# Two-layer expert kernel: ScalarE's order at the seam of the layers, a second PSUM bank for the short token tile, and the place of the last first product

## The diff under test

Three things change in layer 2. On ScalarE, the copy of layer 1's last output tile and the first step (abs) of group 1's softplus now stand ahead of the high term of group 0, behind group 0's ln; before, both stood behind that high term. The short tile's first product goes to bank P26 for even groups and to bank P57 for odd ones, instead of always to P26, and TensorE's wait for the banks before a first product is put differently: after a full tile's group it waits for the first step of that group's `combine` only, and after a short tile's group for the whole `combine` of the group before that one. On TensorE, the first product of group 39 now stands directly behind that of group 38, ahead of the second product of group 36; before, it stood behind the second product of group 36.

```diff
-            def softplus_exp(n):
+            def softplus_abs(n):
                 w = 2 * width(n // PP)
                 a.wait_ge(h2_done, n + 1)
                 if n:
                     a.wait_ge(log_ready, n)
                 nc.scalar.activation(sp_u[:, 0:w], h2[:, n % 2, 0:w], ACT.Abs).then_inc(abs_ready, 1)
+
+            def softplus_exp(n):
+                w = 2 * width(n // PP)
                 a.wait_ge(abs_ready, n + 1)
                 nc.scalar.activation(sp_u[:, 0:w], sp_u[:, 0:w], ACT.Exp, scale=-1.0).then_inc(exp_ready, 1)
...
             def group(n):
                 k, i = n // PP, n % PP
+                if n != 1:
+                    softplus_abs(n)
                 softplus_exp(n)
                 if n == 0:
                     first_term(1)
                 softplus_ln(n)
+                if n == 0:
+                    output_copy(a, TILES - 1)
+                    softplus_abs(1)
                 if i == 1 and 1 <= k <= FIRST2:
                     output_copy2(k - 1)
...
-            group(0)
-            output_copy(a, TILES - 1)
-            for n in range(1, GROUPS2):
+            for n in range(GROUPS2):
                 group(n)
...
                 if not double(n // PP):
                     dve.wait_ge(p34_ready, n + 1)
-                    nc.vector.tensor_copy(h[:, 0], P26[:, 0:NB2]).then_inc(c1_done, 1)
-                    nc.vector.tensor_copy(h[:, 1], P26[:, NB2:2 * NB2]).then_inc(h2_done, 1)
+                    bank = (P26, P57)[n % 2]
+                    nc.vector.tensor_copy(h[:, 0], bank[:, 0:NB2]).then_inc(c1_done, 1)
+                    nc.vector.tensor_copy(h[:, 1], bank[:, NB2:2 * NB2]).then_inc(h2_done, 1)
                     return
...
                 else:
-                    pe.wait_ge(c1_done, n)
-                    if not double((n - 1) // PP) or not double(k):
-                        pe.wait_ge(h2_done, n)
+                    if double((n - 1) // PP):
+                        pe.wait_ge(c1_done, n)
+                    else:
+                        pe.wait_ge(h2_done, n - 1)
                 if not double(k):
                     for f in range(2):
                         for c in range(2):
-                            to = P26[:, NB2 * f:NB2 * f + NB2]
+                            to = (P26, P57)[n % 2][:, NB2 * f:NB2 * f + NB2]
...
             for n in range(GROUPS2):
-                if n + 2 < GROUPS2:
+                if n + 3 < GROUPS2:
                     hidden_in2(n + 2)
+                if n + 4 == GROUPS2:
+                    hidden_in2(n + 3)
                 hidden_out2(n)
```

## The computation

```python
def _moe_ref(x, w_in, w_out):            # layer 1
    h = np.maximum(x @ w_in, 0.0)
    return h * h @ w_out

def _moe2_ref(x, w_in, w_out):           # layer 2
    h = x @ w_in
    g = np.maximum(h, 0.0) + np.log1p(np.exp(-np.abs(h)))
    return g @ w_out
# n_tokens, d_model, d_ff = 2304, 512, 2048; all in fp32
```

## Baseline

| what | value |
|---|---|
| median of 3 runs | 887.7 us (885.62 to 889.67) |
| profiled execution, its own time | 888.14 us |
| its span | 885.2 us |
| mean granted TensorE clock | 0.996 |
| TensorE matmul busy | 871.2 us (98%) |
| VectorE busy | 645.0 us (73%) |
| ScalarE busy | 519.0 us (59%) |
| GpSimd busy | 381.8 us (43%) |
| chain that ended last | 90% TensorE |

### Profiler output for the unedited kernel

One profiled execution on the slowest core, in us unless ns is written; L12 is line 12 of the kernel. 1 busy time (PEld: TensorE's weight loads), 2 busy tenths in 40 slices (PEclk: granted clock), 3 DMA queues, 4 the chain that ended last, 5 costly groups with the idle time before them and its releaser, 6 DMA issues.

```text
span 885.2 us, 15736 instructions
## 1 busy us (share of the span) xinstructions
PE 871.2 (98%) x6259; PEld 816.8 (92%) x6259; DVE 645.0 (73%) x836; ACT 519.0 (59%) x1027; POOL 381.8 (43%) x202
## 2 busy tenths in 40 slices
PE   9999999999999999999999989999999999999997
PEld 7788999999999999999999978999999999999986
DVE  4677767766676665655224888989899999897865
ACT  6556455644645546454466567676677866665553
POOL 8779978688584984859534200000012110000000
PEclk9999999999999999999999999999999999999999
DMA  9754152221424122103322221120245232120201
GB/s 311 239 193 150 45 167 87 70 87 73 140 87 138 30 76 99 46 15 109 125 94 96 71 76 48 49 72 18 79 144 189 84 108 96 48 97 24 96 23 74
DMA packets 35081, 85.65 MB, mean 97 GB/s; under 512 B 3024, under 2 KB 16336, under 8 KB 35008
## 3 DMA queue, kind: packets, MB, share of 16 engines
q1 hardware_dynamic: 35008, 84.65, 28.2%
HBM read 68.39 MB, written 16.25 MB: 96 GB/s over the span
## 4 chain that ended last, share of the span: by engine, by line
PE 90%; POOL 3%; DVE 3%; issue 1%; ACT 1%; DMA 0%; DVEq 0%; ACTq 0%; POOLq 0%
PE bank L829 21%; PE bank L878 21%; PE bank L1820 20%; PE bank L1756 17%; PE bank L1781 3%; PE bank L454 2%; POOL prod L630 2%; PE bank L724 1%; POOL w_lo L907 1%; PE bank L772 1%; PE bank L651 1%; PE bank L797 1%; DVE sp_ln L1669 0%; DVE sp_u L1665 0%; PE bank L541 0%
## 5 line engine op out<-in xcount | busy, mean ns | idle before, releaser
L867 DVE TENSOR_TENSOR g_lo<-bank,g_hi 128x288 fp32r<-128x288 f32 x128 | 58.1, 456 | 146.7 <-ACT g_hi L862 146.6
L630 POOL TENSOR_TENSOR prod<-sc,vt 128x1344 f32<-128x1344 f32 x42 | 134.8, 3230 | 58.7 <-DVE sc L618 50.1
L829 PE MATMUL bank<-x_hi,w_hi 128*128 128x288 f32 x508 | 155.0, 305 | 3.7 <-DVE g_lo L867 3.7
L878 PE MATMUL bank<-g_hi,w_hi 128*128 128x288 f32 x512 | 151.6, 296 | 0.0
L878 PE MATMUL bank<-g_lo,w_hi 128*128 128x288 f32 x512 | 151.1, 295 | 0.0
L878 PE MATMUL bank<-g_hi,w_lo 128*128 128x288 f32 x512 | 151.1, 295 | 0.0
L829 PE MATMUL bank<-x_lo,w_hi 128*128 128x288 f32 x508 | 150.7, 297 | 0.0
L829 PE MATMUL bank<-x_hi,w_lo 128*128 128x288 f32 x508 | 150.6, 296 | 0.0
L584 POOL TENSOR_TENSOR prod<-qt,kt 128x1344 f32<-128x1344 f32 x42 | 130.5, 3117 | 21.4 <-DVE sc L591 17.8
L1756 PE MATMUL bank<-x_hi,w_hi 128*128 128x256 f32 x448 | 126.3, 282 | 1.8 <-DVE h L1649 1.8
L1756 PE MATMUL bank<-x_hi,w_lo 128*128 128x256 f32 x448 | 127.1, 284 | 0.0
(11 more groups left out here) (143 smaller groups left out, 1987.3 us busy)
## 6 DMA issues: line engine op xcount, KB each, us to landing
w_raw<-in_w SPq DMA_DIRECT2D x32, 512.0 KB, 4.8
x_raw<-x_scratch SPq DMA_DIRECT2D x18, 512.0 KB, 4.5
qk<-in_qk_grp SPq DMA_DIRECT2D x12, 576.0 KB, 4.9
kt<-in_k_loc SPq DMA_DIRECT2D x7, 960.0 KB, 4.9
vt<-in_v_loc SPq DMA_DIRECT2D x7, 960.0 KB, 4.7
vg<-in_v_grp SPq DMA_DIRECT2D x16, 320.0 KB, 3.5
x_scratch<-ys SPq DMA_DIRECT2D x32, 144.0 KB, 2.9
y_scratch<-y SPq DMA_DIRECT2D x18, 256.0 KB, 2.3
```

Source lines behind the costliest of these rows:

```text
L630: nc.gpsimd.tensor_tensor(dst, pb, win, ALU.mult).then_inc(prod_ready[m % 2], 1)
L829: last = nc.tensor.matmul(h_ps[f % 2][:, 0:NT], w[:, f, wc], x[:, T % 2, kc], start=(kc == 0 and i == 0), stop=(kc == KC - 1 and i == 2))
L867: nc.vector.tensor_tensor(g_lo[:, f % 2], h_ps[f % 2][:, 0:NT], g_hi[:, f % 2].bitcast(F32), ALU.subtract).then_inc(g_ready, 1)
L878: last = nc.tensor.matmul(y_ps[d][:, 0:NT], w[:, f, wc], g[:, f % 2], start=(f == 0 and i == 0), stop=(f == FC - 1 and i == 2))
```

## Measured

Change in run time: -0.28%.

The changed kernel takes 885.98 us (median of 20 runs, 883.62 to 890.86), the kernel before 888.12 us in 20 runs beside it. The ratio is 0.9972, with a 95% interval of 0.9959 to 0.9985: a gain of about 2.5 us, clear of noise and within half a per cent. The profiled spans are 882.9 and 885.2 us, 2.3 us apart.

What follows compares the result with a forecast made beforehand. The prediction took TensorE to bound the kernel, its matmuls busy for 871.2 of 885.2 us. Its terms, 1.8 + 0.8 + 0.7 = 3.3 us off 887.7, gave 884.4 us, range 882.6 to 886.6.

Steps and rivals of the forecast that it cites:

- The first stop: TensorE before group 3's first product, waiting for group 2's combine: running group 1's abs earlier covers the 1.8 us.
- the weight split that the prediction had named: On VectorE at layer 2's start: one weight split stands in the way, so its work comes only about 2.0 us earlier.
- The second stop: TensorE at group 4's first product: waiting for the first step of group 3's combine, some 1.9 us earlier, removes all 0.8 us.
- everything else which the change touches lies under a busy TensorE: Layer 2 outside the three stops: whatever else the change touches is covered by TensorE's work; no size given.
- The end: Group 39's copy directly behind group 38's softplus: chain to last low term 0.7 us earlier, some 0.5 of 1.2 us left.
- earlier groups running into a transfer or weight split: Second pass, with group 0's high term delayed: new stops of over 4 us, about 892 us; chance of slower 0.05.

## Review

### Why the forecast gain came out smaller: one stop moved on, and a buffer took half of the gain at the end

The main cause of the measured outcome is ScalarE's new order at the seam of the layers. Put alone into the kernel before, it took TensorE's 1.8 us stop at group 3's first product away and brought group 8's second product 2.05 us closer to layer 2's first matmul, the same as the whole change did; the kernel then took 885.64 us, against 889.16 us for the kernel before in that comparison (ratio 0.9954, 0.9937 to 0.9971). Without it, the two other parts together took 888.88 us (ratio 0.9990, 0.9974 to 1.0006).

The prediction was 884.4 us, from 3.3 us of gain; 885.98 us was measured, with 2.5 us of gain by the ratio and 2.40 us between the same points of layer 2 in the two traces. The direction held, and the time lies in the forecast range of 882.6 to 886.6 us. That range is 4 us wide, and the gain was 0.9 us smaller than forecast, so the hit does not vouch for each step, and two of the three fell short. The steps:

**The first stop, forecast to give 1.8 us: right, and a little more.** The reasoning was that group 1's abs needs only group 0's log sum, fits under VectorE's next step, and brings exp and 1+u 2.2 us and VectorE's work 2.0 us earlier. The step 1+u started at 510.40 instead of 512.61, and VectorE's error term at 511.73 instead of 513.70, right behind the weight split that the prediction had named. Group 0's high term was not delayed. TensorE gained 2.05 us at group 8's second product, 84 us into layer 2, and not 1.8: the stop listed as 1.81 us of idle time had cost 2.04 us from start to start, and the copies on ScalarE that this product waits for moved by as much.

**The second stop, forecast to go away whole for 0.8 us: this step failed.** The short tile's second bank with its waits did take away the 0.8 us stop at group 4's first product, but the time, 1.00 us from start to start, was given back: nearly 0.2 us at group 4's second product and 0.8 us at group 8's, where TensorE now stops for 0.86 us. Group 8's second product needs the PSUM banks which ScalarE's copy of the short tile's y empties, and the copy stands behind a softplus chain which runs from group to group through ScalarE and VectorE and which the bank does not make faster. The chain came 1.97 us earlier, all of it through ScalarE's new order, and TensorE can't pass it: in the traces of the kernel before, of the changed one and of either part without the other, the product starts 0.72 or 0.73 us behind the start of the copies. Three measurements show it. With ScalarE's order put alone into the kernel before, group 8's second product was exactly as early (84.39 us behind layer 2's first matmul) as with the bank added. With the bank and the moved product but the old order, it was exactly as late (86.44 us) as in the kernel before, with a stop of 0.85 us ahead of it. And with the copy moved from behind group 9's ln to ahead of its abs in the changed kernel, the stop was gone, that product came 1.06 us earlier and the span fell from 882.9 to 881.7 us.

The false sentence was that everything else which the change touches lies under a busy TensorE. A list of TensorE's longer waits doesn't show where another engine's result arrives only just in time. The chain of waits of the kernel before did: its 0.06 us of "issue" at 578.46 lies between a first and a second product, and but for group 0 these follow each other in layer 2 without a gap. It was a wait for the copy that ends at 578.4. The forecast treated the removed waits as if each counted by itself; two waits on one chain share what the chain gives.

**The end, forecast to give 0.7 us of the 1.2 us stop: right mechanism, a term of half the size.** Group 39's first product did move out of VectorE's way: the copy of its result directly followed group 38's softplus. But the last second product gained only 0.35 us, and 0.86 us of the stop was left where 0.5 was forecast. The move puts group 36's second product 2.9 us later, and ScalarE's high term of group 38 reuses the buffer which that product reads; it started at 870.29 behind TensorE, though its input was ready at 869.6, and group 39's abs queued behind it until 870.83, though its own input was ready at 870.28:

```profile
868.92 0.69 DVE L1678 SCALAR_TENSOR_TENSOR h<-h,sp_ln 128x512 f32<-128x512 f32 x1
869.53 0.42 DVE L1646 COPY h<-bank 128x256 f32<-128x256 f32 x1
869.87 0.41 DVE L1647 COPY h<-bank 128x256 f32<-128x256 f32 x1
```

With a third buffer for group 38, in one execution, the last stop fell from 0.86 to 0.28 us and the last second product came another 0.46 us earlier. The forecast followed what the earlier product releases, not what the later one holds up.

**The sum.** Forecast 1.8 + 0.8 + 0.7 = 3.3 us. Measured between the same points of layer 2: 2.05 us at the start, with nothing for the bank, and 0.35 us at the end, 2.40 us. The prediction had also warned of earlier groups running into a transfer or weight split that doesn't move along with TensorE, for over 4 us. Such a collision did occur, with ScalarE's copies of y in its place, and cost about 1 us.

The Trainium skill, Perfetto Trace Analysis, in its section Matmuls, advises that independent groups of matmuls rotate through different PSUM banks so that their evacuation overlaps the next group. In this case the overlap did come about at group 4's first product (the 0.8 us wait went), and yet group 8's second product came no earlier by it (84.39 us behind layer 2's first matmul with and without the second bank).

### What to carry to other kernels

Where several stops of the busiest engine are released by one chain through other engines, count the gain as what the chain's first link gives, and follow the chain to the next place where the busy engine meets it; an "issue" entry of 0.06 us between two products in the chain of waits marked such a place here. A fixed distance between another engine's instruction and the busy engine's next start (0.72 us here, in trace after trace) confirms it. When a product is moved ahead of another on an in-order engine, list the buffers that the one pushed back still holds, since an engine waiting for one of them also holds up all that stands behind it in its own order.

### What the runs showed of the hardware

A stop of TensorE cost more than its listed idle time. In the kernel before, around the stop of 1.81 us:

```profile
515.99 0.39 PE L1820 MATMUL bank<-w_hi,g_lo 128*128 128x512 f32 x1
518.19 0.36 PE L1756 MATMUL bank<-x_hi,w_hi 128*128 128x256 f32 x1 [1.81 <-DVE h L1649]
518.38 0.28 PE L1756 MATMUL bank<-x_lo,w_hi 128*128 128x256 f32 x1
```

The two starts are 2.20 us apart. In the changed kernel, which doesn't stop there, the same two are 0.23 us apart (516.10 and 516.33), so the stop cost 1.97 us up to the restart, and 0.07 us more as the next matmul followed 0.19 instead of 0.12 us behind: 2.04 us for 1.81 us of idle. By the same count the 0.77 us stop cost 1.00 us, the 0.86 us stop of the changed kernel 1.11 us, and the sliver of 0.06 us cost 0.30 us:

```profile
578.18 0.29 PE L1756 MATMUL bank<-x_hi,w_lo 128*128 128x256 f32 x1
578.52 0.47 PE L1820 MATMUL bank<-w_hi,g_hi 128*128 128x512 f32 x1
578.83 0.39 PE L1820 MATMUL bank<-w_lo,g_hi 128*128 128x512 f32 x1
```

So each stop cost some 0.2 us besides what the profile calls idle. Of the 0.23 us at the first one, 0.16 us is the tail of the matmul ahead of it, which the profile lists at 0.39 us although the next usually starts 0.23 us behind; the other 0.07 us is the wider step after the restart. The ends of matmuls are modelled by the profile, so the starts are the safer measure. It fits that moving the copy of y took away a stop listed as 0.86 us and brought the last second product 1.12 us forward. By the Trainium skill, TensorE: Matmul & The Clock Gate, section Step-by-step: what each phase is for, the drain of one matmul overlaps the fill of the next in an unbroken stream; the trace agrees, in that a matmul is listed at 0.28 us while the next starts 0.12 us behind it, and at each stop this overlap is missing. The granted clock was 1.00 in all of these stretches, with stops and without, so none of it is the clock.
